# Moving ScalarE's copy of an output half by one step in the attention stage of a fused attention and expert kernel

**Profile.** How to read it: one execution, slowest core, us unless ns; L and a number is a source line. 1 busy time by engine, 2 the same in 40 slices (tenths; PEclk the granted TensorE clock), 3 DMA queues, 4 the chain that set the end, 5 groups by cost and what they waited for, 6 DMA issues and landing times.

```text
span 756.3 us, 13441 instructions
## 1 busy us (share of the span) xinstructions
PE 743.0 (98%) x4565; PEld 679.5 (90%) x4565; DVE 477.7 (63%) x928; ACT 376.2 (50%) x675; POOL 301.3 (40%) x348
## 2 busy tenths in 40 slices
PE   8999999999999999999999999999999999999996
PEld 7799899889889999999999998888899998889985
DVE  8999999999998753434443453335376654565430
ACT  5988888888898411111111124443436444455521
POOL 7877777878888664333334100111110111000111
PEclk9999999999999999999999999999999999999999
DMA  7897788678410131211111031004146767866400
GB/s 213 234 277 205 207 235 215 193 193 217 127 33 29 57 98 51 64 52 42 42 42 42 0 127 55 29 29 139 42 158 209 241 189 232 257 219 205 156 25 23
DMA packets 54677, 98.33 MB, mean 130 GB/s; under 512 B 7042, under 2 KB 21390, under 8 KB 54625
## 3 DMA queue, kind: packets, MB, share of 16 engines
q1 hardware_dynamic: 50390, 87.69, 39.5%
q0 software_dynamic: 2240, 6.31, 2.4%
q10 hardware_dynamic: 1995, 3.65, 2.0%
HBM read 57.99 MB, written 22.89 MB: 107 GB/s over the span
## 4 chain that ended last, share of the span: by engine, by line
PE 87%; DVE 8%; issue 2%; ACT 1%; POOL 1%; POOLq 0%; DVEq 0%
PE ps_s L1003 13%; PE ps_t L1162 13%; PE ps_s L1243 8%; PE ps_t L1003 7%; PE ps_t L956 6%; PE ps_p L1273 6%; PE ps_t L1273 6%; PE ps_s L1248 4%; DVE pT_l L1629 3%; PE ps_o L1003 3%; PE ps_p L1003 3%; PE ps_s L941 3%; PE ps_s L942 3%; DVE negmax L1609 3%; PE ps_o L971 2%
## 5 line engine op out<-in xcount | busy, mean ns | idle before, releaser
L745 POOL TENSOR_SCALAR probs<-probs,rden,alone 128x768 f32<-128x768 f32 x95 | 93.0, 991 | 33.5 <-DVE rden L1623 33.2
L1629 DVE TENSOR_TENSOR pT_l<-ps_t,pT_h 128x384 fp32r<-128x384 f32 x192 | 97.5, 549 | 3.4 <-ACT pT_h L1333 2.5
L1003 PE MATMUL ps_s<-xn,w_h 128*128 128x384 f32 x384 | 97.5, 334 | 0.0
L1323 ACT ACTIVATE probs<-ps_s,negmax 128x768 f32<-128x768 f32 x96 | 86.9, 905 | 16.5 <-DVE negmax L1609 16.1
L1609 DVE TENSOR_REDUCE negmax<-ps_s 128x1 f32<-128x770 f32 x96 | 91.1, 948 | 3.1 <-PE ps_s L942 2.5
L1333 ACT ACTIVATE pT_h<-ps_t 128x384 fp32r<-128x384 f32 x192 | 85.0, 490 | 13.9 <-PE ps_t L956 12.6
L956 PE MATMUL ps_t<-ident,probs 128*128 128x128 f32 x576 | 86.7, 281 | 2.7 <-DVE pT_l L1629 1.5
L1797 DVE TENSOR_TENSOR expert_w<-piece,expert_w 128x2048 fp32r<-128x2048 f32 x32 | 72.5, 2288 | 17.3 <-ACT expert_w L1491 17.2
L880 POOL DMA_INDIRECT out_dram<-rows_out,rows_in x16 | 16.0, 1001 | 167.4 <-ACT rows_out L1521 167.4
L956 PEld LDWEIGHTS ps_t<-ident,probs 128*128 128x128 f32 x576 | 63.7, 141 | 20.6 <-DVE pT_l L1629 8.6
L1003 PEld LDWEIGHTS ps_s<-xn,w_h 128*128 128x128 f32 x384 | 69.4, 188 | 0.0
(11 more groups left out here) (298 smaller groups left out, 1688.5 us busy)
## 6 DMA issues: line engine op xcount, KB each, us to landing
piece<-in_moe_w_dram SPq DMA_DIRECT2D x32, 1024.0 KB, 6.4
routed<-filler SPq DMA_DIRECT2D x60, 257.0 KB, 4.8
k_a<-qk_h SPq DMA_DIRECT2D x28, 192.0 KB
rows_in<-routed ACTq DMA_DIRECT2D x7, 481.9 KB, 4.6
rawv<-in_v_dram SPq DMA_DIRECT2D x8, 384.0 KB, 6.3
w_raw<-in_moe_w_gate_dram SPq DMA_DIRECT2D x12, 256.0 KB, 3.0
w_raw<-in_moe_w_val_dram SPq DMA_DIRECT2D x12, 256.0 KB, 3.3
wo_raw<-in_moe_w_out_dram SPq DMA_DIRECT2D x12, 256.0 KB, 2.7
```

Of the source, the lines that this page charges most:

```text
L745: nc.gpsimd.tensor_scalar(pr, pr, rden[:, j:j + 1], alone[:, j:j + 1], ALU.mult, ALU.add).then_inc(norm_done, 4 - own if j % 3 == 1 else 1)
L1003: mm = nc.tensor.matmul(unit_banks[tg][w][:, 0:G], a_[par][:, w, c, :], xn_at(tg, part, c), start=(n == 0), stop=(n == 3 * C - 1))
L1323: nc.scalar.activation(probs[:, j].rearrange("p (a n) -> p a n", a=2), third(ps_s[j % 2]), ACT.Exp, bias=negmax[:, j:j + 1], accum_out=psu ...
L1629: nc.vector.tensor_tensor(pT_l[u % 4][:], ps_t[kt % 2][:, 0:G], pT_h[u % 4][:].bitcast(F32), ALU.subtract).then_inc(low_ready, 1)
```

**Old kernel.**

| what | value |
|---|---|
| time, median of 3 runs | 757.99 us (757.68 to 758.33) |
| the profiled execution: its own time, its span | 758.07 us, 756.3 us |
| busy over the span: PE, PEld, DVE, ACT, POOL | 743.0, 679.5, 477.7, 376.2, 301.3 us |
| the stretch 40 to 200 us (attention): DVE busy | 157.35 of 160 us |
| the same: ACT busy | 138.34 of 160 us |
| the same: PEld busy | 143.92 of 160 us |
| ACT idle before exponentials, for DVE's maximum | 16.1 us, 48 times |
| ACT idle before high parts, for PE's transposes | 12.6 us, 32 times |

**Task.**

```python
q_bits = (einsum('bhsd,dk->bhsk', q, proj) > 0)      # and k_bits; 6 bits name a bucket
mask   = q_bucket[:, :, :, None] == k_bucket[:, :, None, :]
scores = where(mask, scale * q @ k.T, -1e9)           # 2 batches x 8 heads, 768 x 768, head_dim 64
attn   = exp(scores - scores.max(-1)) ; attn /= attn.sum(-1) + 1e-9
x      = (attn @ v) rearranged to 1536 x 512
x      = (silu(xn @ w_gate) * (xn @ w_val)) @ w_out   # xn: RMS norm of x, times rms_g; d_ff 1536
# then each row goes to the one of 8 experts that its gate picks:
out    = gate_w * eom * (relu(x @ w1[e]) @ w2[e])
```

**Change tried.**

`half_out` of a group was issued at steps 2, 5, 8 and 11, behind the exponentials. It is now issued at steps 3, 6, 9 and 0, between the high parts and the exponentials. In the draining period only the copy that falls on step 0 moves; the later ones stay. One `high_xn` of the last full pair goes from step 3 to step 2. `x_out` and `denoms` of VectorE are untouched.

```diff
-        HIGHS_BESIDE_EXPS = {1: 0, 3: 1, 5: 2, 7: 3, 10: 4}
+        HIGHS_BESIDE_EXPS = {1: 0, 2: 1, 5: 2, 7: 3, 10: 4}
...
                     Pt, g, jj = steps_of(P, j, LAG)
                     if (j >= LAG and s) or (j < LAG and before):
                         highs(Pt, g, jj)
+                    Pv, g, jj = steps_of(P, j, LAG + 2)
+                    if jj == 2 and ((j >= LAG + 2 and s) or (j < LAG + 2 and before and s) or j == 0 and not s):
+                        half_out(Pv, g)
                     if s:
                         exps(P, j)
                     Pv, g, jj = steps_of(P, j, LAG + 1)
-                    if jj == 2 and ((j >= LAG + 1 and s) or (j < LAG + 1 and before)):
+                    if jj == 2 and j < LAG + 1 and not s:
                         half_out(Pv, g)
```

**Estimate beforehand.** VectorE was taken to bound the attention stage. Hidden waits removed (2.1 us), less losses where pairs begin (0.7), plus the last full pair (0.4), gave 1.8 us saved: 756.2 us, range 754.8 to 758.0.

**Effect.** About level: a run takes 0.22% less time than it did.

The kernel takes 756.21 us (median of 11 runs, 755.88 to 756.54) against 757.92 us for the kernel before in the same comparison: a ratio of 0.9978, 95% interval 0.9970 to 0.9985, or 1.71 us less. The profiled execution has a span of 754.5 us, against 756.3.

The account below looks back on a forecast made before the run.

Parts of the forecast that it names:

- VectorE sets the pace: Attention stage: VectorE is busy for 157.35 of the 160 us from 40 to 200, so it bounds the stage.
- hidden wait: VectorE's first low part, behind the reciprocal, is held about 0.08 us in nearly every group by ScalarE's copy.
- 26 groups held: Of the 32 attention groups, about 26 lose their 0.08 us wait on VectorE: 2.1 us gained.
- The beginnings of pairs: Where ScalarE also scales queries, a 0.2 us delay costs about 0.1 us, seven times: 0.7 us back.
- a better spread of ScalarE's work: In the last full pair, where ScalarE is fullest, spreading its work may give 0.4 us.
- The later exponentials: Exponentials 0.1 to 0.25 us later, mostly absorbed; otherwise 0.1 us lost per group, about 759.8 us; slower by over 0.2%: 0.10.

**Why the prediction was right, and which term was off.**

The kernel became 1.71 us faster (757.92 to 756.21 us, ratio 0.9978, interval 0.9970 to 0.9985), and 756.2 us was forecast. The main cause: the 0.49 us copy of the output half stood right before ScalarE's high parts. VectorE, busy for 157.4 of 160 us of the attention stage, needs the first of them for its first low part behind a group's reciprocal. It was held by about 0.1 us for it in 23 of the 32 groups, where no idle time is listed, and by 0.41 and 0.50 us in two groups of the last full pair. The reordering takes that away. Shown from the other side: with the order of before and the copy cut from 384 to 96 columns (0.49 to 0.25 us, so that part of the output half was left out), the kernel took 755.27 us, and the eight groups of pairs 5 and 6 took 55.23 us, as with the reordering (55.20) and not as before (56.00).

Point by point (a group is measured from the start of its reciprocal to the start of the next one):

- That VectorE sets the pace and has a hidden wait was forecast from one comparison: a low part that started exactly at the end of the reciprocal, where a free one starts 0.08 us earlier. Right. After the change it starts 0.07 us before that end. The Trainium skill, "Perfetto Trace Analysis", section "DVE / Act Engine Instruction (TENSOR_ADD, Activation, etc)", says that a row ends with the acknowledged write, while the next instruction may begin its reads when the one in front is done executing. So a row can start before the last one's end, and rows that merely touch may hide a wait; the 0.07 us here agree.
- 26 groups held, at 0.08 us each, 2.1 us in all, were forecast. Right in kind and nearly in size: the trace before has 23 groups with the hidden wait and three with a listed one (0.34, 0.41 and 0.50 us). In pairs 1 to 6 there are 20 groups that no pair's beginning disturbs: 12 gained 0.94 us and 8 gained 0.80 us, 1.74 us together, or 0.09 us each. The one among them that had not been held gained only 0.03 us. In pair 0 the group with the listed wait gained 0.21 us.
- The beginnings of pairs, where ScalarE also scales queries, were forecast to give back 0.7 us, seven at 0.1 us. There are five (queries are scaled for pairs two ahead, so only in pairs 1 to 5). Their groups grew by 0.15, 0.23, 0.17 and 0.14 us in pairs 2 to 5 and by 0.30 us in pair 1, about 1.0 us together. The four were among the held groups, whose gain of 0.08 us each they lost too, so the beginnings cost about 1.3 us. This is the term that was mis-sized: too many beginnings, at less than half of the price. Two things were underrated. ScalarE's second high part now waits for a transpose that the copy used to cover (0.95 instead of 0.87 us for the two), so in pairs 2 to 5 the next step's high part is later against the reciprocal by 0.29 to 0.38 us (for instance 2.32 against 2.01 us) and not by 0.2. And VectorE comes about 0.07 us sooner by then. With the scaling put one step later the loss turned into a gain: those groups took 6.88 to 6.95 us instead of 7.14 to 7.22, and the kernel 754.64 us.
- The last full pair was given 0.4 us, for a better spread of ScalarE's work. It gained 1.03 us, and the stages behind it took 0.58 us more, so 0.45 us net: the net was about right, the two parts of it were not foreseen. The listed waits of 0.41 and 0.50 us before were gone. But behind the second one ScalarE had the same list to work off before it could make the next high parts, a table load of 1.28 us among it. They began 3.35 us behind the reciprocal (3.04 before), and VectorE waited 0.26 us for them. One step later it waited 0.55 us for high parts that had themselves waited 0.68 us for TensorE's transposes; what held those is not shown. With the change in the last pair alone the pair took 21.53 us, as with the whole change (22.56 before), and the kernel 757.38 us against 757.71, which the intervals don't tell from no change. With the moved piece of the next stage's input put back to its old step the pair took 21.54 us, so the gain is the copy's.
- The later exponentials were named as the way to a slower kernel. Measured from the reciprocal they came 0.28 us later (0.69 against 0.41 us), a little more than the 0.1 to 0.25 us of the forecast, and away from the pairs' beginnings no group took over 0.02 us more. They were absorbed as forecast.

In the terms of the forecast's sum, 2.1 - 0.7 + 0.4 = 1.8 us, the two traces show about 2.2 - 1.3 + 0.45, or 1.4 us. The other 0.4 us of the 1.8 us between the spans lies before the first group, where the kernels do not differ. There the first group's reciprocal started anywhere from 17.84 to 18.56 us in the seven profiles, with the same program ahead of it; ScalarE's waits for its first input transfers differ from profile to profile (the longest 1.45 us before and 0.96 us after). The 1.71 us between the medians has an interval of about 1.1 to 2.3 us, so it agrees with 1.4 us too; how close it came to the forecast is in part luck.

**What to carry to other kernels.**

Where an engine shows as nearly full, compare how closely its rows follow one another in different places: a row that starts at the end of the one before, where its like starts earlier elsewhere, may be waiting, though no idle time is listed; here these waits were 0.08 us each. On the engine that feeds it, put work that nobody waits for behind the piece that the full engine needs next, and look at each step for other extras, since two of them in one step bring the wait back: here one line more, the scaling a step later, was worth another 1.3 us (1.01 us in pairs 1 to 4 and 0.33 us in the stretch before them). And measure such changes between the starts of like instructions in the trace: where the order did not differ, such stretches repeated to about 0.1 us (for instance 112.51 to 112.62 us for pairs 1 to 4), while the difference between medians of whole runs had an interval of about 1 us.

**What the runs showed of the hardware.**

- The view of waits can move against the time: VectorE's listed waits for ScalarE's high parts rose from 2.5 to 3.6 us while the kernel became faster, since the waits of about 0.1 us that went were in no list, while the five that came at the beginnings of pairs, 1.47 us together, are listed.
- The copy of 64 x 384 took 0.49 us and that of 64 x 96 took 0.25 us on ScalarE (0.486 and 0.245 us, medians), so 0.24 us for 288 columns (0.83 ns a column) and about 0.17 us that no shortening takes away. The Trainium skill, "ScalarE: Activation LUTs", section "What ACT_TABLE_LOAD costs", has 0.833 ns for an element and 0.186 us fixed for a form without pointer operands: the slope agrees, the fixed part is a little smaller here.
- The gain of a held group was 0.06 to 0.09 us in pairs 1 to 4 and 0.09 to 0.12 us in pairs 5 and 6, where the two low parts behind the reciprocal took 0.99 instead of 1.02 us. The short copy in the old place showed the same difference, so it does not come from the order. What makes it is left open.
